# Second MLP: upper and lower products in pairs of blocks instead of singly

**Profiler page.** How to read it: one execution, slowest core, us unless ns; L and a number is a source line. 1 busy time by engine, 2 the same in 40 slices (tenths; PEclk the granted TensorE clock), 3 DMA queues, 4 the chain that set the end, 5 groups by cost and what they waited for, 6 DMA issues and landing times.

```text
span 860.5 us, 17223 instructions
## 1 busy us (share of the span) xinstructions
PE 851.6 (99%) x6353; PEld 716.8 (83%) x6353; DVE 662.1 (77%) x1274; ACT 586.1 (68%) x1091; POOL 407.5 (47%) x544
## 2 busy tenths in 40 slices
PE   8999999999999999999999999999999999999998
PEld 5666766666677988989899999999999999999997
DVE  7999999999947885656673978668668767767965
ACT  4888998888876655545674766676666667666664
POOL 4666888676636867536521333333333333333331
PEclk9999999999999999999999999999999999999999
DMA  6813431343001210000035000000000000000000
GB/s 169 227 30 85 110 97 45 85 112 127 3 2 50 67 57 1 1 2 1 1 98 189 33 1 38 1 1 38 0 1 21 17 1 1 37 0 1 37 0 37
DMA packets 30813, 39.16 MB, mean 46 GB/s; under 512 B 4752, under 2 KB 18448, under 8 KB 30736
## 3 DMA queue, kind: packets, MB, share of 16 engines
q1 hardware_dynamic: 30352, 37.99, 15.4%
q10 hardware_dynamic: 384, 0.16, 0.1%
HBM read 33.43 MB, written 4.72 MB: 44 GB/s over the span
## 4 chain that ended last, share of the span: by engine, by line
PE 91%; DVE 4%; issue 2%; POOL 1%; ACT 1%; DMA 0%; SPq 0%; DVEq 0%
PE m_ps L1526 23%; PE f_ps L1668 23%; PE y_all L1549 12%; PE s_ps L1429 9%; PE o_ps L1475 8%; PE h_ps L1576 7%; PE t_ps L1445 3%; PE h_ps L1400 3%; DVE ntop L1106 2%; PE s_ps L1424 1%; DVE kept L1116 1%; PE lt_ps L1563 1%; POOL w_lo L547 1%; POOL thresh L563 1%; PE l_ps L1440 0%
## 5 line engine op out<-in xcount | busy, mean ns | idle before, releaser
L685 POOL TENSOR_TENSOR w_lo<-w_rest,w_hi 128x512 fp32r<-128x512 f32 x82 | 110.3, 1346 | 246.4 <-ACT w_hi L869 246.4
L1526 PE MATMUL m_ps<-y_hi,w 128*128 128x384 f32 x768 | 212.2, 337 | 0.0
L1526 PEld LDWEIGHTS m_ps<-y_hi,w 128*128 128x128 f32 x768 | 140.4, 188 | 4.2
L745 ACT ACTIVATE expd<-s_ps,ntop 128x576 f32<-128x576 f32 x144 | 106.2, 742 | 39.6 <-DVE ntop L1106 38.2
L1526 PE MATMUL m_ps<-y_lo,w 128*128 128x384 f32 x384 | 129.0, 336 | 0.0
L869 ACT CAST w_hi<-w_rest 128x512 fp32r<-128x512 f32 x82 | 51.0, 622 | 108.0 <-PE f_ps L1668 104.4
L1327 DVE SCALAR_TENSOR_TENSOR g<-u,z 128x384 f32<-128x384 f32 x96 | 53.7, 559 | 84.5 <-ACT u L885 84.5
L1116 DVE SCALAR_TENSOR_TENSOR kept<-s_ps,thresh,expd 128x576 f32<-128x576 f32 x144 | 112.3, 816 | 2.1
L1106 DVE TENSOR_REDUCE ntop<-s_ps 128x1 f32<-128x576 f32 x144 | 107.4, 757 | 8.3 <-PE s_ps L1429 1.2
L1668 PE MATMUL f_ps<-w_hi,g_lo 128*128 128x512 f32 x282 | 111.6, 396 | 0.0
L1668 PE MATMUL f_ps<-w_lo,g_hi 128*128 128x512 f32 x282 | 111.4, 395 | 0.0
(11 more groups left out here) (157 smaller groups left out, 1751.0 us busy)
## 6 DMA issues: line engine op xcount, KB each, us to landing
q_sb<-q_t SPq DMA_DIRECT2D x28, 288.0 KB, 4.9
v_sb<-v_main SPq DMA_DIRECT2D x16, 256.0 KB, 3.1
stage<-w_in SPq DMA_DIRECT2D x8, 512.0 KB, 4.9
stage<-w_in SPq DMA_DIRECT2D x16, 256.0 KB, 2.9
out<-o_sb SPq DMA_DIRECT2D x5, 768.0 KB, 3.5
w_rest<-w_out SPq DMA_DIRECT2D x7, 512.0 KB, 6.2
k_sb<-k_t SPq DMA_DIRECT2D x21, 144.0 KB, 4.5
stage<-w_out SPq DMA_DIRECT2D x4, 512.0 KB, 6.3
```

The source lines that it names most:

```text
L685: nc.gpsimd.tensor_tensor(w4[1][n % 2], w4_rows(n % F2, 1)[:, 0, :], f32(w4[0][n % 2]), ALU.subtract).then_inc(w4lo_made, 1)
L745: nc.scalar.activation(expd[:, tile % 2, :].rearrange("p (a b) -> p a b", a=2), s_ps[tile % 2][:, :, 0:HALF], ACT.Exp, bias=ntop[:, tile % ...
L1526: last = nc.tensor.matmul(m_ps[n % 4][:, 0:GC], w[n % F2][:, k, :], y[odd][:, k, :], start=(k == 0 and m == 0), stop=(k == C - 1 and m == 2))
```

**Old kernel.**

| what | value |
|---|---|
| time, median of 3 | 861.14 us |
| the profiled execution's own time / its span | 862.19 us / 860.5 us |
| TensorE matmul busy, whole span | 851.6 us (99%) |
| VectorE, ScalarE, GpSimd busy, whole span | 662.1, 586.1, 407.5 us |
| TensorE busy between 600 and 840 us | 240 of 240 us, granted clock 1.00 |
| chain of waits from 600 us on | f_ps 50.3%, m_ps 48.5%, o_sb copy 0.3% |

**Computes.**

```python
def _moe2_ref(x, w_in, w_out):          # x 2304 x 512, w_in 512 x 2048, w_out 2048 x 512
    h = x @ w_in
    g = np.maximum(h, 0.0) + np.log1p(np.exp(-np.abs(h)))
    return (g @ w_out).astype(np.float32)
```

**Patch.** TensorE makes two upper products in a row and then two lower ones; LAG becomes 4. ScalarE no longer converts one block of w_out after each block's activation, but two after each odd block, and the last two such conversions are placed around the last exponential. VectorE's copy of `f_ps` moves from the second block of a group to the fourth.

```diff
-LAG = 3
+LAG = 4
...
             mlp1(MT // 6, 4)
-            w4_high(2, 2)
-            w4_high(3, 3)
+
+            def blocks_high(i, n):
+
+                for m in (n - 3, n - 2):
+                    w4_high(2 * F2 * i + m, m % (2 * F2))
...
                 soft(j, j)
-                w4_high(j, j)
+                if j % 2 == 1:
+                    blocks_high(0, j)
...
             def mlp2(i, n):
                 soft(2 * F2 * i + n, n)
-                w4_high(2 * F2 * i + n, n)
+                if n % 2 == 1:
+                    blocks_high(i, n)
...
-            for n in range(2 * F2 - 2, 2 * F2):
-                soft(F2 * (MG - 2) + n, n)
+            n, last = 2 * F2 - 1, F2 * MG - 1
+            soft(last - 1, n - 1)
+            w4_high(last - 3, n - 3)
+            exponential(last, n)
+            w4_high(last - 2, n - 2)
+            one_plus(last, n)
+            logarithm(last, n)
...
-                if n % F2 == LAG - 2 and within(group, MG - 1):
+                if n % F2 == LAG - 1 and within(group, MG - 1):
                     def between():
                         outputs(group)
...
-            def mlp2(i, n):
+            def upper(i, n):
                 j = 2 * F2 * i + n
                 if within(j, F2 * MG):
...
                         up(j, n)
-                j = 2 * F2 * i + n - LAG
+
+            def lower(i, n):
+                j = 2 * F2 * i + n
                 if within(j, F2 * MG):
                     if isinstance(j, int) and j == 0:
 
                         pe.wait_ge(y_out, C * MG - 1)
-                    down(2 * i + (n - LAG) // F2, j, (n - LAG) % (2 * F2))
+                    down(2 * i + n // F2, j, n % (2 * F2))
+
+            def mlp2(i, n):
+
+                if n % 2 == 0:
+                    upper(i, n)
+                    upper(i, n + 1)
+                    lower(i, n - LAG)
+                    lower(i, n + 1 - LAG)
```

**Predicted.** The prediction took TensorE's matmul stream, without idle time from the first lower product on, to bound the kernel. 861.1 us minus 2.9 for fewer alternations plus 0.4 for one stall gave 858.6 us, range 857.6 to 861.0.

**After the run.** The edit hardly moved the run time (-0.27%).

| | before | after |
|---|---|---|
| time, median of 11 runs each | 861.27 us (860.79 to 862.54) | 859.00 us (858.27 to 860.03) |
| ratio | | 0.9973, 95% interval 0.9965 to 0.9980 |
| profiled execution: its own time / span | 862.19 / 860.5 us | 858.56 / 856.8 us |
| TensorE matmul busy | 851.6 us | 847.0 us |
| VectorE, ScalarE, GpSimd busy | 662.1, 586.1, 407.5 us | 702.7, 584.4, 410.2 us |

The kernel became 0.27% faster. The two profiled spans differ by 3.7 us, but 1.06 us of that lies ahead of the first upper product (it starts at 438.10 us before and at 437.04 us after), in code that the change doesn't touch. In the eight kernels profiled for this study that start lay between 436.9 and 438.4 us. So the stretch to compare is from the first upper product to the end of the last lower one: 857.32 - 438.10 = 419.22 us before, 853.69 - 437.04 = 416.65 us after, 2.57 us less.

The account below looks back on a forecast made before the run.

Parts of the forecast that it names:

- TensorE's matmul stream is the whole path: From the first lower product at 464 us to the end, TensorE's matmuls are the whole chain of waits, 4.18 us a block.
- The alternation costs 0.024 us for an upper block behind a lower one and 0.04 us for a lower block behind an upper one, and pairing halves that: In TensorE's steady state, switching between upper and lower blocks itself costs time; making them in pairs gives back 2.9 us.
- Both are paid about 92 times: Over TensorE's stream, both switching costs are paid about 92 times before, 5.9 us, and 46 times in pairs.
- One stall of 0.4 us at lower block 92: Near the end, block 92's conversion has only lower product 91 (2.04 us) to hide behind; TensorE stalls about 0.4 us.
- No new waits in the middle: Mid-stream, other engines gain room: 6.2 us to make a converted block, 4.2 us instead of 2.1 to empty f_ps banks.
- The strongest case against: At every lower pair, ScalarE's paired conversions cause 46 waits of 0.2 us, 9 us, about 867 us; slower given 0.06.

**Why the prediction was right.**

The prediction was 858.6 us against 859.0 measured. Its main step holds: the alternation itself costs time and pairing gives half of it back. Two smaller steps came out right in their sum without being right in their parts.

**TensorE's matmul stream is the whole path.** Right but for one stall at the end, which was forecast. From the first lower product on TensorE had no idle time before, and after it has one stall of 0.48 us. Nothing that the change does to the other engines could save time there, only what TensorE itself does from one matmul to the next.

**The alternation costs 0.024 us for an upper block behind a lower one and 0.04 us for a lower block behind an upper one, and pairing halves that.** Right in size: two upper and two lower blocks took 8.37 us before and 8.30 after. Over 43 such steps (471.15 to 828.34 us) the kernel after took 8.307 each, against 2 x 4.187 = 8.374 before. Over the 46 pairs that is 0.067 x 46 = 3.1 us, where 2.9 were forecast. This is the main cause of the measured gain: TensorE changes half as often between matmuls of 384 and of 512 columns, and fewer of its matmuls are slow. The prediction gave no reason for the cost. The runs did: with the lower products made 384 columns wide, as wide as the upper ones, single and paired order both took 4.16 us for an upper and a lower block, with 0.173 us from each matmul to the next even over the borders. So in the running stream it is the change of width between 384 and 512 columns. The other engines are not the cause: with the splitting of w_out left out, and GpSimd idle, two upper and two lower blocks still took 4.18 and 4.12 us. With four blocks in a row instead of two (and the splitting of w_out left out in both) the time from the first upper product to the end of the last lower one was 414.55 instead of 416.08 us, another 1.53 us.

**"Both are paid about 92 times", a price per change.** The sum was right and the picture behind it was not. When each block was split so that there were twice as many changes, a block took 4.194 us instead of 4.187, not 4.25. In runs of nine matmuls or more, what is paid is about 4 ns on average for each of the first nine lower matmuls behind a change, and for each of the first six or seven upper ones. In the single order a lower block is nine matmuls long, so it was slow from end to end, and more changes could hardly make it slower (2.09 us instead of 2.08). The twelve upper matmuls could have become slower and did not: the six behind three lower matmuls took 1.06 us, the six behind six lower ones 1.04, as if undisturbed. That part was not explained. Counting changes gave the right number because the runs of matmuls in both orders are at least nine long; for shorter runs it would have been wrong.

**One stall of 0.4 us at lower block 92.** Right in place and cause, and close in size partly by luck: it took 0.48 us. The forecast had 0.15 us from rows of before (the conversion ends 2.42 us behind the start of block 90's last matmul, and TensorE wants it after 2.27) and added 0.25 for the weight load and the signal, for which it had no row. The signal and restart took 0.14 us (845.13 to 845.27). Another 0.19 came from GpSimd's subtraction, which took 1.48 us instead of 1.29; the forecast did not have that. With the splitting of w_out left out, so that there was no stall, the time from the first upper to the last lower product was 0.57 us shorter. That is the stall and the slower restart together. It leaves about 2.5 of the 3.1 us, and 2.57 were measured. When the last upper blocks were taken out of the pair, block 92 did not wait but block 93 did, for 0.30 us, for the same reason: with two slots, a block's conversion has only one lower product to hide behind once no upper products are left.

**No new waits in the middle.** Right. TensorE shows no idle time there. The strongest case against was that every pair of lower blocks would wait for its conversion as the last one does, for about 867 us; it did not come about.

**The time.** 2.57 us were gained from the first upper to the last lower product, 2.27 between the medians. The difference of 0.3 was not traced. It is well within what the part ahead of the first upper product varies by: its end differs by up to 1.5 us from one profiled kernel to another.

**What to carry to other kernels.**

Where TensorE is busy all the time, compare the distance between matmul starts, not busy shares: a stream that shows 99% busy can still hold some tenths of a per cent. Where two stages of different matmul width take turns, try longer runs of each before changing over, if the buffers allow: here, with 384 and 512 columns, only what a run has beyond its first nine matmuls or so goes at full pace. With runs of three and six, in the kernel with twice the changes, the time was nearly that of before (4.194 us a block instead of 4.187). When work is batched, look at the ends of the stream: a double buffer that was refilled in time with one consumer of each kind in between can be late where only one kind is left.

**What the runs showed that was not expected.**

- The 4 ns behind a change of width end within a block: spacing 0.231 us on average for nine matmuls of 512 columns and 0.227 from the tenth on, 0.177 for the first six or seven and then 0.173 us at 384 columns. A stall does the same: with lower matmuls of 384 columns in the single order, TensorE once waited for VectorE, and the six matmuls behind the restart took 0.178 us each without any change of width. Which part of the engine does it was not found, nor whether other widths behave alike. The undisturbed spacings are 13 ns above columns divided by 2.4 GHz (213.3 and 160 ns), each matmul having its own weight load and float32 operands split in two. The Trainium skill, "TensorE: Matmul & The Clock Gate", section "Wait — 56ns, not 53.3ns?", has back-to-back matmuls at columns over 2.4 GHz plus about 2.5 ns, 215.7 ns for 512. The trace disagrees: 227 ns here, and the measurement decides for this stream.
- VectorE's busy time rose by 40.6 us though it does the same work. Its subtraction of u and z took 1030 ns on average over the kernel instead of 559. That is 45 us more for this instruction alone. The timelines of GpSimd and VectorE after show one case:

```profile
703.94 3.21 POOL L685 TENSOR_TENSOR w_lo<-w_rest,w_hi 128x512 fp32r<-128x512 f32 x2 [6.48 <-ACT w_hi L869]
```

```profile
704.34 1.65 DVE L1337 SCALAR_TENSOR_TENSOR g<-u,z 128x384 f32<-128x384 f32 x1
```

The instruction that reads two tensors of SBUF starts while GpSimd subtracts and takes 1.65 us. In the stretch from 620 to 836 us it took 1072 ns on average, and 555 ns in the kernel that leaves GpSimd's subtractions out there. The Trainium skill, "SBUF — State Buffer", section "SBUF: two separate sides", says that GpSimd and a VectorE instruction with two SBUF inputs share a port pair, and that the later one is blocked for the whole of the other's instruction. The trace agrees that the later one is the one that takes longer: 1.65 us here instead of 0.56. It costs nothing in the middle, where TensorE does not wait for VectorE. It may also be what made the last subtraction of GpSimd 0.19 us longer. There VectorE, with two SBUF inputs, came first:

```profile
843.41 0.56 DVE L1353 TENSOR_TENSOR g_lo<-g,g_hi 128x384 fp32r<-128x384 f32 x1
843.65 1.47 POOL L685 TENSOR_TENSOR w_lo<-w_rest,w_hi 128x512 fp32r<-128x512 f32 x1 [4.98 <-ACT w_hi L869]
```

When the last upper blocks were taken out of the pair, the subtraction for block 93 began alone at 847.13 and took 1.29 us, and VectorE, coming second at 847.60, took 1.24 instead of 0.56. No run changed VectorE's work alone, so this cause is likely and not shown.
